# Four products of a recurrence issued so that all four 64x64 tiles of TensorE's array take turns

## The edit

- `ka` writes its output to the other partition half (`half(1 - i)`) and is issued in turn with `a` of the next unit (`pe_a_ka`), in steps 1 and 4 instead of 4 to 7.
- `rhs` is split over two banks; the part from v and the part from the state go to different banks and quadrants in turn, in two rounds (`pe_rhs_begin`, `pe_rhs_end`).
- `ut` and `u` are issued in turn, `u` with its output in the other half and in one bank instead of two (`pe_ut_u`).
- In `vrur` the v part and the U part are issued in turn, v on the diagonal and U off it.
- Around it: other banks and another order of the products; both `kb` of a unit in step 7; `a`, `ka` evictions and decays in other steps on ScalarE and VectorE; `decay` has 6 buffers instead of 5, `w_raw` one plus four for the first chunks; loads of w and a and stores of p go chunk by chunk; v_nu is loaded in two parts.

```diff
-        TENSOR_ORDER = [("rhs", 0, 0), ("kb", 0, 1), ("first", 0, 0),
-                        ("sn", 0, 0), ("u", 0, 0), ("ut", 0, 0),
+        TENSOR_ORDER = [("rhs", 0, 0), ("sn", 0, 0), ("first", 0, 0),
+                        ("a", 2, 0), ("ka", 1, 0), ("ut", 0, 0), ("u", 0, 0),
                         ("st", 0, 0), ("vrur", 0, 0),
                         ("rhs", 0, 1), ("y", 0, 0), ("first", 0, 1),
-                        ("sn", 0, 1), ("u", 0, 1), ("ut", 0, 1), ("a", 2, 0),
-                        ("st", 0, 1), ("vrur", 0, 1), ("a", 2, 1),
-                        ("y", 0, 1), ("ka", 1, 0),
-                        ("ka", 1, 1), ("kb", 1, 0)]
+                        ("a", 2, 1), ("ka", 1, 1), ("ut", 0, 1), ("u", 0, 1), ("sn", 0, 1),
+                        ("st", 0, 1), ("vrur", 0, 1),
+                        ("y", 0, 1),
+                        ("kb", 1, 0), ("kb", 1, 1)]
...
+        def pe_a_ka(pe, g, c):
+            u_a, u_ka = g + 2, g + 1
+            n_a, n_ka = 2 * u_a + c, 2 * u_ka + c
...
+            for q in range(TQ):
+                if unit_in(u_a):
+                    for i in range(2):
+                        last = nc.tensor.matmul(o_a[half(i), q * L:(q + 1) * L], b_sb[half(i, D), u_a % 2, c, q],
+                                                a_sb[half(i, D), n_a % 5, q], start=True, stop=True)
...
+                if unit_in(u_ka):
+                    for i in range(2):
+                        last = nc.tensor.matmul(o_ka[half(1 - i), q * L:(q + 1) * L], k_sb[half(i, D), c, q],
+                                                a_sb[half(i, D), n_ka % 5, q], start=True, stop=True)
...
+        def pe_rhs_begin(pe, n):
...
+            for q in range(TQ // 2):
+                for i in range(2):
+                    rhs_from_state(n, q + TQ // 2, i, False)
+                for i in range(2):
+                    last = rhs_from_v(n, q, i, False)
+            last.then_inc(rhs_begun, 1)
+
+        def pe_rhs_end(pe, n):
+            pe.wait_ge(rhs_begun, n + 1)
+            for q in range(TQ // 2):
+                for i in range(2):
+                    state_part = rhs_from_state(n, q, i, True)
+                for i in range(2):
+                    v_part = rhs_from_v(n, q + TQ // 2, i, True)
...
+        def pe_ut_u(pe, n):
...
             for q in range(TQ):
                 for i in range(2):
-                    last = nc.tensor.matmul(bank[4][half(i, D), q * L:(q + 1) * L], rhs_sb[half(i), q],
+                    feat = nc.tensor.matmul(o_ut[half(i, D), q * L:(q + 1) * L], rhs_sb[half(i), q],
                                             t_sb[half(i), c, q], start=True, stop=True)
-            last.then_inc(bank_filled[4], 1)
+                for i in range(2):
+                    tok = nc.tensor.matmul(o_u[half(1 - i), q * D:(q + 1) * D], t_sb[half(i), c, q],
+                                           rhs_sb[half(i), q], start=True, stop=True)
...
-            for q in range(TQ):
-                for i in range(2):
-                    nc.tensor.matmul(bank[6 + i][half(0), q * L:(q + 1) * L], v_sb[half(i, D), c, q],
-                                     r_sb[half(i, D), c, q], start=True, stop=True)
             emptied(pe, "ut", n)
             for q in range(TQ):
                 for i in range(2):
-                    last = nc.tensor.matmul(bank[6 + i][half(1), q * L:(q + 1) * L], u_feat[half(i, D), q],
+                    nc.tensor.matmul(bank[6 + i][half(i), q * L:(q + 1) * L], v_sb[half(i, D), c, q],
+                                     r_sb[half(i, D), c, q], start=True, stop=True)
+                    last = nc.tensor.matmul(bank[6 + i][half(1 - i), q * L:(q + 1) * L], u_feat[half(i, D), q],
                                             r_sb[half(i, D), c, q], start=True, stop=True)
...
                     n = 2 * g
                     if s == 0 and now:
-                        pe_rhs(pe, n)
-                        pe_kb(pe, n + 1)
+                        pe_rhs_begin(pe, n)
+                        pe_rhs_end(pe, n)
+                        pe_sn(pe, n)
                         pe_first(pe, n)
...
+                    elif s == 1:
+                        if now:
+                            pe_cross(pe, n)
+                        if soon or later:
+                            pe_a_ka(pe, g, 0)
+                        if now:
+                            pe_ut_u(pe, n)
...
                     elif s == 7 and soon:
-                        pe_ka(pe, n + 3)
                         pe_kb(pe, n + 2)
-                    if s == 4 and later:
-                        pe_a(pe, n + 4)
-                    elif s == 5 and later:
-                        pe_a(pe, n + 5)
-                    elif s == 6 and soon:
-                        pe_ka(pe, n + 2)
+                        pe_kb(pe, n + 3)
```

More of the change, by code:

```diff
@@ L46, in sem @@
             return ctx.enter_context(nc.semaphore(name))
-        bank = [ctx.enter_context(nc.psum_tensor(f"bank{i}", [P, 512], F32)) for i in range(8)]
+        low = [ctx.enter_context(nc.psum_tensor(f"bank{i}", [P, 512], F32)) for i in range(4)]
+        pair = ctx.enter_context(nc.psum_tensor("pair", [P, 2, 512], F32))
+        high = [ctx.enter_context(nc.psum_tensor(f"bank{i}", [P, 512], F32)) for i in range(6, 8)]
+        bank = low + [pair[:, 0], pair[:, 1]] + high
         ident = sb(ctx, "ident", [P, P])
@@ L110, in x_part, with o_part @@
             return x_f[:, kk * BLK:(kk + 1) * BLK]
-        def o_part(kk):
+        def o_part(kk, blk):
             if kk == 2:
                 return o_sb[:]
+            if kk == 0 and blk < NJ - 2:
+                return y_sb[:].rearrange("p q t -> p (q t)")
             return p_sb[:, kk].rearrange("p q t -> p (q t)")
@@ L125, in rwkv_mlp_kernel @@
         vector_set = sem("vector_set")
-        w_loaded = [sem(f"w_loaded{i}") for i in range(2)]
+        w_loaded = [sem(f"w_loaded{i}") for i in range(4)]
         a_loaded = [sem(f"a_loaded{i}") for i in range(4)]
@@ L329, in gpsimd_program, with load_w, load_a @@
                 load_piece2(pool, i)
[L333 to L348, removed]
+        def load_w(sp, n):
+            if n < NT:
+                if n > 4:
+                    sp.wait_ge(decay_ready, n)
+                to = w_first[:, n] if n < 4 else w_raw[:]
+                sp.dma_start(to.rearrange("p q t -> p (q t)"),
+                             wF[n // 2, :, n % 2].rearrange("p q t -> p (q t)")).then_inc(w_loaded[n % 4], 16)
+        def load_a(sp, n):
+            if n < NT:
+                u, c = divmod(n, 2)
+                multiplied(sp, "rhs", n - 5)
+                sp.dma_start(a_sb[:, n % 5].rearrange("p q t -> p (q t)"),
+                             aF[u, :, c].rearrange("p q t -> p (q t)")).then_inc(a_loaded[n % 4], 16)
         def load_b(sp, u):
@@ L378, in load_late, with store_p @@
                              rF[u].rearrange("p c q t -> p (c q t)")).then_inc(r_loaded, 16)
[L379 to L385, removed]
-                dst = p_dram.rearrange("(h i c q) s t -> h i c s q t", h=2, i=2, c=2)
-                for c in range(2):
-                    emptied(sp, "a", 2 * u + c)
-                    for h in range(2):
-                        for i in range(2):
-                            rows = slice(L * i + C * h, L * i + C * h + C)
-                            sp.dma_start(dst[h, i, c], p_sb[rows, c, :, C * h:C * h + C]).then_inc(p_stored, 16)
+                for i in range(2):
+                    sp.dma_start(v_nu[half(i), :, i].rearrange("p c q t -> p c (q t)"),
+                                 vN[u, i].rearrange("p c q t -> p c (q t)")).then_inc(v_nu_loaded, 16)
+        def store_p(sp, n):
+            if n < NT:
+                u, c = divmod(n, 2)
+                if c == 0:
+                    wait(sp, p_loaded, 32 * u)
+                dst = p_dram.rearrange("(h i c q) s t -> h i c s q t", h=2, i=2, c=2)
+                emptied(sp, "a", n)
+                for h in range(2):
+                    for i in range(2):
+                        rows = slice(L * i + C * h, L * i + C * h + C)
+                        sp.dma_start(dst[h, i, c], p_sb[rows, c, :, C * h:C * h + C]).then_inc(p_stored, 16)
         def load_p(sp, u):
@@ L463, in sync_program @@
             load_w(sp, 0)
+            load_w(sp, 1)
             load_b(sp, 0)
             load_a(sp, 0)
+            load_a(sp, 1)
             load_k(sp, 0)
[L467 removed]
+            load_w(sp, 2)
+            load_w(sp, 3)
             load_b(sp, 1)
[L469 removed]
+            load_a(sp, 2)
+            load_a(sp, 3)
             store_p(sp, 0)
+            store_p(sp, 1)
             load_p(sp, 0)
             load_v_tok(sp, 0)
[L473 to L474 removed]
+            load_w(sp, 4)
+            load_late(sp, 0)
+            store_p(sp, 2)
+            store_p(sp, 3)
             store_t(sp, 0)
@@ L553, in pe_rhs @@
             wait(pe, state_ready, n if c else n - 2)
-            for q in range(TQ):
```

(68 more changed lines are left out.)

258 lines of the change are left out of this document (134 added, 124 removed).

## The computation

```python
for t in range(S):                       # B=4, H=8, S=768, D=40
    y[:, :, t] = einsum('bhd,bhde->bhe', rt, state)
    Sa = einsum('bhde,bhe->bhd', state, at)
    state = state * wt[:, :, None, :] - einsum('bhd,bhe->bhde', Sa, bt) + einsum('bhd,bhe->bhde', vt, kt)
x = y as (3072, 320)
h = x @ w_in;  x = maximum(0.01 * h, h) @ w_out                          # 320 -> 2048 -> 320
out = (sigmoid(x @ w_gate) * (x @ w_val)) @ w_out2                       # 320 -> 1536 -> 320
```

## Where the time went without the edit

| what | value |
|---|---|
| profiled execution, its own time | 1234.62 us |
| its span | 1232.9 us |
| PE busy | 1136.8 us (92%) |
| DVE busy | 647.5 us (53%) |
| ACT busy | 385.6 us (31%) |
| POOL busy | 107.3 us (9%) |
| k_sb load, issue to landing (median) | 3.9 us |
| b_sb load, issue to landing (median) | 4.9 us |

### Profiler output for the unedited kernel

One profiled execution on the slowest core, in us unless ns is written; L12 is line 12 of the kernel. 1 busy time (PEld: TensorE's weight loads), 2 busy tenths in 40 slices (PEclk: granted clock), 3 DMA queues, 4 the chain that ended last, 5 costly groups with the idle time before them and its releaser, 6 DMA issues.

```text
span 1232.9 us, 35763 instructions
## 1 busy us (share of the span) xinstructions
PE 1136.8 (92%) x15840; PEld 983.9 (80%) x15840; DVE 647.5 (53%) x1292; ACT 385.6 (31%) x722; POOL 107.3 (9%) x99
## 2 busy tenths in 40 slices
PE   3269679999999999999999999799999999999998
PEld 3268668887888788878888887688888888888887
DVE  7596867676667766676766322344323232232322
ACT  2022233333432333333334232454222222232322
POOL 6011112011011101010100000000000000000000
PEclk9965569999999899999999999899999999999999
DMA  6528252525242524252414211422010101010000
GB/s 179 173 68 229 70 144 72 136 50 158 73 136 49 158 74 134 49 159 74 134 35 147 44 44 61 135 98 82 1 56 1 56 1 56 1 56 1 22 1 22
DMA packets 132489, 99.79 MB, mean 81 GB/s; under 512 B 96368, under 2 KB 108656, under 8 KB 132336
## 3 DMA queue, kind: packets, MB, share of 16 engines
q1 hardware_dynamic: 129888, 85.06, 25.2%
q0 software_dynamic: 2448, 12.45, 2.7%
HBM read 78.61 MB, written 18.87 MB: 79 GB/s over the span
## 4 chain that ended last, share of the span: by engine, by line
PE 47%; DMA 1%; DVE 1%; SPq 1%; issue 1%; ACT 1%; ACTq 0%; DVEq 0%
PE bank L730 21%; PE bank L679 5%; PE bank L750 3%; PE bank L748 3%; PE bank L749 3%; PE bank L694 1%; PE bank L695 1%; PE bank L696 1%; DMA x_f<-x 1%; PE bank L698 1%; PE bank L699 1%; PE bank L634 0%; DMA x<-y_sb 0%; DVE prod L1061 0%; DVE t_unit L1065 0%
## 5 line engine op out<-in xcount | busy, mean ns | idle before, releaser
L1107 DVE TENSOR_TENSOR g_lo<-g_full,g_hi 128x512 fp32r<-128x512 f32 x168 | 116.2, 692 | 240.2 <-ACT g_hi L885 240.0
L1159 DVE TENSOR_TENSOR g_full<-bank,h_sb 128x512 f32<-128x512 f32 x72 | 49.8, 692 | 207.4 <-PE bank L730 198.3
L679 PE MATMUL bank<-x_hi,w_up 128*128 128x512 f32 x480 | 140.1, 423 | 11.5 <-ACT x_hi L894 7.5
L885 ACT CAST g_hi<-g_full 128x512 fp32r<-128x512 f32 x168 | 104.4, 621 | 134.7 <-DVE g_full L1159 131.6
L1061 DVE TENSOR_TENSOR prod<-t_unit,p_unit 128x126 f32<-128x126 f32 (+22 forms) x372 | 113.5, 305 | 31.1 <-DMA p_unit<-p_dram 19.7
L878 ACT ACTIVATE g_full<-bank 128x512 f32<-128x512 f32 x96 | 57.4, 598 | 230.9 <-PE bank L679 224.1
L730 PE MATMUL bank<-x_hi,up 128*128 128x512 f32 x480 | 125.5, 391 | 0.0
L1065 DVE TENSOR_TENSOR t_unit<-t_unit,prod 128x126 f32<-128x126 f32 (+22 forms) x372 | 114.7, 308 | 12.8
L679 PEld LDWEIGHTS bank<-x_hi,w_up 128*128 128x128 f32 x480 | 86.8, 194 | 31.8 <-ACT x_hi L894 7.9
L730 PEld LDWEIGHTS bank<-x_hi,up 128*128 128x128 f32 x480 | 88.2, 188 | 15.8
L942 ACT ACTIVATE h_sb<-bank 128x512 f32<-128x512 f32 x72 | 43.1, 598 | 131.8 <-PE bank L730 131.8
(11 more groups left out here) (118 smaller groups left out, 2106.2 us busy)
## 6 DMA issues: line engine op xcount, KB each, us to landing
w_raw<-in_wF SPq DMA_DIRECT2D x24, 260.0 KB, 3.4
b_sb<-in_bF SPq DMA_DIRECT2D x12, 512.0 KB, 4.9
a_sb<-in_aF SPq DMA_DIRECT2D x24, 256.0 KB, 5.2
k_sb<-in_kF SPq DMA_DIRECT2D x12, 512.0 KB, 3.9
p_unit<-p_dram SPq DMA_DIRECT2D x24, 256.0 KB, 4.0
v_sb<-in_vF SPq DMA_DIRECT2D x12, 512.0 KB, 4.7
r_sb<-in_rF SPq DMA_DIRECT2D x12, 512.0 KB, 6.9
stage<-in_w_out POOLq DMA_DIRECT2D x7, 640.0 KB, 4.9
```

What stands on the lines that cost most here:

```text
L679: last = nc.tensor.matmul(up_bank(m)[:], lhs, rhs, start=(e == 0), stop=(e == len(products) - 1))
L885: nc.scalar.copy(g_hi[:, m % 2], g_full[:]).then_inc(g_hi_ready, 1)
L1107: nc.vector.tensor_tensor(g_lo[:, m % 2], g_full[:], g_hi[:, m % 2].bitcast(F32), ALU.subtract).then_inc(g_lo_ready, 1)
```

## A guess before measuring

TensorE was taken to bound the kernel where the change acts. From 1234 us, minus 62 (60 beside the first MLP, 2 from the first four chunks) plus 6 for new waits gave 1178 us, range 1160 to 1206.

## Measured

New time over old: 0.9598, so faster.

The changed kernel took 1186.06 us (median of 4 runs, 1180.71 to 1189.73), the kernel before 1234.93 us beside it (4 runs, 1232.26 to 1238.90). The ratio is 0.9598, with a 95% interval of 0.9552 to 0.9645.

The account below looks back on a forecast made before the run.

Parts of the forecast that it names:

- The rate of four quadrants: Four product groups reach the transposes' some 16 ns an instruction, against about 34 ns on two tiles, saving 3.0 us a chunk.
- a and k scores: Masked scores a and k scores, 2.2 us apart, were to take 1.15 us together, minus 1.05 us a chunk.
- rhs: This product was to go from 1.85 to 1.05 us a chunk, minus 0.8 us.
- U in both layouts: These products were to go from 1.85 to 1.1 us a chunk, minus 0.75 us.
- masked scores of v and U: Some 1.6 us in all, with 26 instructions in 0.97 us, was to become 1.2 us a chunk, minus 0.4 us.
- The share beside the MLP: About 20 of the 24 chunks run beside the first MLP, at 3.0 us a chunk: minus 60 us.
- The new waits: Shorter steps give VectorE and ScalarE's copies less cover, and a and k scores move earlier: 6 us back.
- the strongest way to a slower kernel: Late k and b loads, then GpSimd multiplies before the joint a and k product: 70 us, kernel about 1248 us.
- Ahead of the MLP: The first four chunks wait for a chain across engines and give perhaps 2 us.
- Slower?: Chance 0.06 of a slower kernel, if the k and b load chain ran 7 us late in each of ten units.

## Review

### Why the prediction was right, and where its terms were off

The prediction was 1178 us with a range of 1160 to 1206 us; 1186.06 us was measured, 4.0% under the kernel before. The main cause of the gain is that four groups of small products now keep all four 64x64 quadrants of TensorE's array busy at once: beside the first MLP they took 87.9 us instead of 143.6 us, with the same number of instructions. About 23 us of that were given back as new waits of TensorE.

**The rate of four quadrants.** The prediction took its rate from the transposes, which already used four quadrants at about 16 ns an instruction against 34 ns in a product on two, and expected the four groups to save 3.0 us a chunk. Measured, it is 2.99 us: a and k scores 2.21 to 1.14 us (1.07; forecast 1.05), rhs 1.84 to 1.19 (0.65; forecast 0.8), U in both layouts 1.86 to 1.21 (0.65; forecast 0.75), masked scores of v and U 1.71 to 1.09 (0.62; forecast 0.4). The last was put too low because the length before was read from 26 instructions in the first of its two loops, at 0.97 us; as a whole the product took 1.52 to 1.84 us. Two lengths before were read roughly: 480.49 to 482.4 us for rhs is 1.91 us and not 1.85, and U, begun at 489.36, ended at 491.31 us and not about 491.2; the means of all chunks, 1.84 and 1.86 us, are what the prediction used. Here each of the chunk values is the sum over the stretch beside the MLP divided by its chunks.

**That the quadrants are the cause** was shown by taking them apart. With the products issued in turn but put on two quadrants only, the kernel took 1236.65 us, as much as before the change. With four quadrants but the products issued one behind the other, it took 1215.61 us, since products on different quadrants overlap at their ends by themselves. In turn, on four, it takes 1186.06 us. So with the new order of steps in place, four quadrants instead of two are worth about 21 us and taking turns about 30 us more. What the new order of steps, banks and loads is worth by itself was not separated: the kernel on two quadrants has it and was no faster than before, but its four groups took about 151 us against 143.6, since it lacks an overlap at the ends of products that the kernel before already had. Merging the two loops of one product in the kernel before, the masked scores of v and U, took it from 1235.63 to 1223.30 us.

**The share beside the MLP.** Twenty of 24 chunks times 3.0 us made 60 us; 55.7 us were measured in the four pairs (a and ka are made one or two units ahead, so 16 chunks of a and 18 of ka lie in that stretch, and 19 of rhs), and 58.5 us of PE's busy time.

**The new waits were mis-sized.** The prediction took 6 us back; the idle time of PE beside the MLP rose from 9.3 to 32.1 us, by 22.8 us. This is the term that was off by the most. The largest wait is the mechanism that was named as the strongest way to a slower kernel: k and b are loaded late, land 7 us after issue (3.9 and 4.9 us before), and GpSimd's multiplies come next, ahead of the product that makes the scores of a and of k in turn, in the second of a unit's eight steps. It cost 11.1 us beside the MLP and not 70. It comes from the place of that product, not from its shorter time, since it was 11.0 us long also with the products issued one behind the other, and 10.9 us on two quadrants. The other waits grew as the products shrank: all idle time was 16.8 us on two quadrants, 23.2 us with one product behind the other on four, and 32.1 us in turn. Behind both stands GpSimd: with its multiplies cut to a 64th of the positions the changed kernel fell by 33 us to 1153.01 us, and the kernel before by only 9 us.

**Ahead of the MLP** the prediction gave 2 us; the profiled executions show 182.7 us before and 169.4 after, 13.3 us. That is the second mis-sized term, and it made up for two thirds of the first. With one product behind the other the stretch was 173.5 us long and on two quadrants 175.5, so about 7 us come from the new order of loads and decays and about 6 us from the products, on one profiled execution each. Which edit of that order brings the 7 us was not tried.

**The sum.** In the two profiled executions, 55.7 us saved in the four groups, 2.8 us in other products, 13.3 us ahead of the MLP, less 22.8 us of waits beside it and 1.8 us behind it, make 47 us. The forecast was 60 plus 2 less 6, 56 us. The mechanism and the rate were right; that the total came within 8 us is in part luck, as an error of 17 us and one of 11 us went opposite ways.

**Slower?** It was given 0.06, by a chain that would have to be 7 us late in each of ten units. The waits were 0.6 to 4.1 us, seven times.

What stays open is whether the remaining waits can be had. Four reorderings of GpSimd and VectorE moved them between the product of a and k scores, g_lo (the low part of the MLP's hidden values) and y (the recurrence's result), both made by VectorE; the best, with k and b loaded chunk by chunk, g_lo ahead of VectorE's work on the inverse and the decay at the end of the third of the eight steps, took 1178.81 us against 1186.06, two ratios (0.9548 and 0.9598) whose intervals overlap. A second buffer for k, which would let the load go earlier, was not tried.

### What to carry to other kernels

Count quadrants, not busy time: a product of 64 rows or fewer and 64 columns or fewer that runs on two of the four quadrants leaves half the array idle while PE reads as fully busy. Give a partner that is ready at the same time the other two quadrants, by writing its output to the other partition half, and issue the two alternately; measure the rate on a product of the kernel that does this already. Where the kernel was PE-bound, expect part of the gain back as waits of the engines that were hidden, and look first at chains that the new order moved closer to their reader. Here, moving work within two in-order queues that also slow each other mostly moved the wait: one such move of six columns cost 25 us.

### What the hardware showed that was not expected

- A quadrant took a new float32 instruction of 64 columns every 58 ns, whether two or four of them worked; with all four at work, their starts lay 6 to 8 ns apart, in groups of four. Over the joint product of a and k scores that is 15 ns an instruction (0.98 us for 64), against 24 ns with the products one behind the other (1.52 us) and 30 ns on two quadrants (1.92 us). The Trainium skill, "TensorEngine Tiling (Array Packing)", section "Key Properties", says that tiles load weights and multiply in parallel; the trace agrees.
- A wait can cost more than its length. In the changed kernel PE stood idle 0.44 us until 396.55 and 1.26 us until 398.57, and then ran an MLP step of 16 matmuls in 5.42 us instead of 3.85. Windows of its trace there:

```profile
380.00:396.00 16.00, 15.91 (x331) 13.03 (x329) 12.69 (x33) 6.74 (x14) 0.00 (x0) 1.00 0.69 187
...
400.00:404.00 4.00, 4.00 (x13) 2.88 (x11) 1.16 (x1) 1.21 (x2) 2.58 (x3) 0.62 0.28 108
```

The granted clock was 1.00 (2.4 GHz) before the idle time and 0.62 just behind it, which is mostly the lower level of 1.2 GHz. Over the stretch beside the first MLP the mean was 0.99 before the change and 0.97 after it. No experiment shows that the idle time was the cause, and over that whole stretch the first MLP took no longer than before (308.4 us against 308.8).
- A VectorE instruction of 0.27 us took 1.2 to 1.4 us beside a multiply of GpSimd. Most of GpSimd's multiplies took 1.2 to 1.3 us, but one, at 345.29 us beside VectorE's scan for the decay, took 2.11 us, and the scan 2.33 us instead of 1.23.
